# Two MLP products on one core: chunks issued in threes, alternately, instead of twelve and twelve

## The chip, the cores and the metric

The kernel runs on one NeuronCore of a Trainium2 chip. The metric is the device time of one execution in microseconds (us); the figure of the kernel before is the median of three runs. The profiled execution is one further run, taken by the hardware profiler.

## The reference, cut to what matters

```python
def _attn_ref(q, k, v, tau):              # (4, 8, 576, 64) each
    scores = scale * np.matmul(q, k.transpose(0, 1, 3, 2))
    thresh = np.max(scores, axis=-1, keepdims=True) - tau
    scores = np.where(scores >= thresh, scores, -1000000000.0)
    ...
    return np.matmul(attn, v)
def _moe_ref(x, w_in, w_out, s, b):       # x 2304 x 512, w_in 512 x 2048, w_out 2048 x 512
    r = np.maximum(x @ w_in, 0.0)
    g = s * (r * r) + b
    return g @ w_out
def _moe2_ref(x, w_in, w_out, alpha):
    h = x @ w_in
    g = np.maximum(h, 0.0) + alpha * np.minimum(h, 0.0)
    return g @ w_out
```

The output is the second MLP of the first MLP of the attention's output, all in fp32.

## The kernel before, in words

Attention comes first and takes about the first 336 us; the change does not touch it. It leaves its result, turned, in x_raw, as 4 chunks of 128 features by 2304 tokens.

**How an fp32 product is made.** Each operand is split into a high part that holds the bits the fp32r format keeps and a low part, the rest. `three` (lines 791 to 795) issues three matmuls into one accumulator: high by high, high by low, low by high. Their lines are 793, 794 and 795, and since all products go through this helper, the trace names them by their operands.

**The MLPs.** Each of the two goes over 6 token tiles of TOK = 384 tokens (NT = 6). The hidden layer of 2048 is cut into FC = 16 chunks of 128, the model dimension of 512 into DC = 4. For a tile, `up(j)` makes hidden chunk j: 4 times three matmuls of 384 columns (12) into h_bank[j % 2], with w_in as the stationary operand and x_hi or x_lo as the moving one. ACT and DVE turn the chunk into g_hi and g_lo (two buffers each, by j % 2). `down(j)` then multiplies it by chunk j of w_out. In the first MLP (`down1`) that is again 4 times three matmuls of 384 columns, w_out stationary, into four accumulator banks acc[0] to acc[3], one after another. In the second (`down2`) g is stationary and w_out moving, 3 times three matmuls of 512 columns (9), into acc[0] to acc[2]. Every matmul has its own weight load.

**The order on PE** is written out: SKEW = 2, so step j of a tile issues up(j) and then down(j - 2). A tile has 18 steps: steps 0 and 1 hold only an up, steps 2 to 15 both, steps 16 and 17 only a down. Ahead of its first matmul, `up(j)` waits until ACT has emptied the bank (r_ok, from j = 2 on) and for its weights (w_ok); in step 0, ahead of each of its four threes, for a chunk of x (x_ok). `down(j)` waits for g_lo (g_ok), for its weights, and for j = 0 until the accumulators have been copied out (acc_free in the first MLP, three y_ok in the second). The last matmul of an up counts up_done, the last of a down counts down_done.

**What follows an up.** First MLP, `square_relu` on ACT (lines 587 to 593) and DVE (735 to 743): ACT waits for up_done, writes act_r = relu (line 590); DVE squares and scales it (738); ACT writes g_hi (593) once the square is there and down_done says that down(j - 2) is through with this buffer; DVE writes g_lo (741), which releases down(j). Second MLP, `leaky` (595 to 602 and 745 to 752): ACT writes act_n and act_r (598, 599), DVE joins them (748), ACT writes g_hi (602), DVE g_lo (751). Each engine executes in the order written, chunk after chunk.

**Tile ends.** After chunk 15 ACT writes x_hi of the next tile in four pieces (line 517) and DVE x_lo (732); then, after the last down, the accumulators are copied out: in the first MLP into x_raw by ACT (607) and DVE (757), in the second into y_sb by ACT (647) and DVE (782), from where SP's queue stores them (423). Between the two MLPs PE waits for all copies (line 966).

**Weights.** The first MLP's w_in was loaded during attention. Its w_out is fetched by SP in chunks through four staging slots during its first tile, the weights of the second MLP during the first one's last tile. ACT writes their high parts (511), POOL the low parts (447, 450), in an order written out ahead (lines 222 to 231), and counts w_ok.

Of the kernel before, what the change touches and what calls it, by code (L numbers as in the profile page):

```python
# [32 lines left out]
P = 128  # L33
# [4 lines left out]
def attention_mlp_mlp(nc, q, k, v, tau, w_in1, w_out1, s, b, w_in2, w_out2, alpha, out):  # L38
# [14 lines left out]
    FC = DF // P  # L53
    DC = DM // P
    TOK = 3 * P
    NT = N // TOK
    SUB = TOK // P
# [6 lines left out]
    with ExitStack() as whole, ExitStack() as attention_memory:  # L64
        def sb(name, shape, dt=F32, where=whole):
            return where.enter_context(nc.sbuf_tensor(name, shape, dt))

        def sem(name):
            return whole.enter_context(nc.semaphore(name))


        win_hi = sb("win_hi", [P, DC, DF], F32R)
# [3 lines left out]
        win_lo = sb("win_lo", [P, DC, DF], F32R)  # L76
# [40 lines left out]
        x_hi = sb("x_hi", [P, DC, TOK], F32R)  # L117
        x_lo = sb("x_lo", [P, DC, TOK], F32R)
        wout_hi = sb("wout_hi", [P, FC, DM], F32R)
        wout_lo = sb("wout_lo", [P, FC, DM], F32R)  # L120
        g_hi = sb("g_hi", [P, 2, TOK], F32R)
        g_lo = sb("g_lo", [P, 2, TOK], F32R)
# [8 lines left out]
        h_bank = [psum[:, i, 0:TOK] for i in range(2)]  # L131
        alpha_bank = psum[:, 2, :]
        acc = [psum[:, 4 + c, :] for c in range(4)]
# [35 lines left out]
        w_ok = sem("w_ok")  # L169
        x_hi_ok = sem("x_hi_ok")  # L170
        x_ok = sem("x_ok")
        up_done = sem("up_done")
# [3 lines left out]
        g_ok = sem("g_ok")  # L176
        down_done = sem("down_done")
        acc_free = sem("acc_free")
        y_ok = [sem(f"y_ok{i}") for i in range(SUB)]
# [3 lines left out]
        def wait(eng, sm, value):  # L183

            if not (isinstance(value, int) and value <= 0):
                eng.wait_ge(sm, value)
# [41 lines left out]
        for j in range(FC + OUT2_LAG):  # L228
            WEIGHTS += [("in2", j)] if j < FC else []
            WEIGHTS += [("out2", j - OUT2_LAG)] if j >= OUT2_LAG else []  # L230
        STAGED = [m for m, (kind, _) in enumerate(WEIGHTS) if kind != "in1"]

        def split(kind, j):

            return WEIGHTS.index((kind, j)) + 1
# [48 lines left out]
        class Turn:  # L284


            def __init__(self, pair, number):
                _, i, self.tails = TURNS[number]
                self.pair, self.at = pair, pair * TURNS_PP + number
                self.early = number < TURNS_PP // 2  # L290
                self.i, self.count = i, pair * TPP + i
                self.head, self.q0 = i % 2, (i // 2) * P

        def turns_at(n0, l):

            for back in (l % POS, l % POS + POS):
                start = Use(n0, l - back)
                for number, (step, _, _) in enumerate(TURNS):
                    if start.inside and step == back:
                        yield Turn(start.pair, number)  # L300
# [489 lines left out]
        def _(pe):  # L790
            def three(dst, lhs, rhs, first, final):

                nc.tensor.matmul(dst, lhs[0], rhs[0], start=first, stop=False)  # L793
                nc.tensor.matmul(dst, lhs[0], rhs[1], start=False, stop=False)  # L794
                return nc.tensor.matmul(dst, lhs[1], rhs[0], start=False, stop=final)  # L795
# [124 lines left out]
            pe.wait_ge(const_in, 3 * DMA)  # L920
            nc.tensor.transpose(alpha_bank[:, 0:FC], alpha_rows[:], ident[0:FC, 0:FC]).then_inc(alpha_turned, 1)

            def up(tiles, j, weight):

                if j >= 2:
                    pe.wait_ge(r_ok, tiles * FC + j - 1)
                wait(pe, w_ok, weight)
                for c in range(DC):
                    if j == 0:
                        pe.wait_ge(x_ok, tiles * DC + c + 1)  # L930
                    lhs = [x[:, c, j * P:(j + 1) * P] for x in (win_hi, win_lo)]
                    rhs = [x[:, c, :] for x in (x_hi, x_lo)]
                    mm = three(h_bank[j % 2], lhs, rhs, c == 0, c == DC - 1)
                mm.then_inc(up_done, 1)

            def down1(i, j, weight):
                pe.wait_ge(g_ok, i * FC + j + 1)
                wait(pe, w_ok, weight)
                if j == 0:
                    pe.wait_ge(acc_free, (i + 1) * DC)  # L940
                for c in range(DC):
                    lhs = [x[:, j, c * P:(c + 1) * P] for x in (wout_hi, wout_lo)]
                    rhs = [x[:, j % 2, :] for x in (g_hi, g_lo)]
                    mm = three(acc[c][:, 0:TOK], lhs, rhs, j == 0, j == FC - 1)
                mm.then_inc(down_done, 1)

            def down2(i, j, weight):
                pe.wait_ge(g_ok, (i + NT) * FC + j + 1)
                wait(pe, w_ok, weight)
                if j == 0:  # L950
                    for sub in range(SUB):
                        pe.wait_ge(y_ok[sub], i + 1)
                for sub in range(SUB):
                    lhs = [x[:, j % 2, sub * P:(sub + 1) * P] for x in (g_hi, g_lo)]
                    rhs = [x[:, j, :] for x in (wout_hi, wout_lo)]
                    mm = three(acc[sub], lhs, rhs, j == 0, j == FC - 1)
                mm.then_inc(down_done, 1)

            SKEW = 2
            with pe.Fori(0, NT) as i:  # L960
                for j in range(FC + SKEW):
                    if j < FC:
                        up(i, j, split("in1", j))
                    if j >= SKEW:
                        down1(i, j - SKEW, split("out1", j - SKEW))
            pe.wait_ge(acc_free, (NT + 1) * DC)
            with pe.Fori(0, NT) as i:
                for j in range(FC + SKEW):
                    if j < FC:
                        up(i + NT, j, split("in2", j))  # L970
                    if j >= SKEW:
                        down2(i, j - SKEW, split("out2", j - SKEW))


# [25 lines left out]
```

## Time and profile before

| | |
|---|---|
| median of 3 runs | 1149.88 us (1149.60 to 1151.83) |
| profiled execution, its own time | 1150.09 us |
| its span, first to last instruction | 1148.3 us |
| PE busy | 1118.0 us, 97% of the span |
| DVE, ACT, POOL busy | 51%, 47%, 22% |
| one steady tile of the first MLP | 67.20 us |
| one steady tile of the second MLP | 66.70 us |

PE, DVE, ACT and POOL are the matmul, vector, scalar and GpSimd engines. A timeline line gives the start in us from the span's start, the duration in us, the engine, the line of the kernel, the operation, what it writes and reads, its shape, and in brackets how long the engine was idle before it and what ended that. A matmul is listed until its modelled end, some 0.34 us for 384 columns, while the next one starts already about 0.17 us after it; distances between starts are what a stream costs. PEld is the load of the stationary operand and PEclk the granted clock of PE.

### The profile page before, as it was taken

What the parts mean: (1) busy time and instruction counts of PE and PEld (TensorE: products, weight loads), DVE (VectorE), ACT (ScalarE), POOL (GpSimd) and SP (SyncE); (2) the same over time, 40 slices, a digit from 0 to 9 for tenths busy, and PEclk for the clock granted to TensorE, in tenths of its full rate; (3) what the DMA queues carried; (4) which work ended last, traced back from release to release, by engine and by line L of the source; (5) the groups of instructions that cost most, each with busy time, mean ns of one, the idle gap of its engine ahead of it and who ended that gap; (6) DMA issues with size and microseconds to landing.
All of it is one profiled execution on the core that took longest, in us unless ns stands there. A gap on an engine that the chain in (4) does not pass through costs nothing.

```text
span 1148.3 us, 20861 instructions
## 1 busy us (share of the span) xinstructions
PE 1118.0 (97%) x6457; PEld 987.4 (86%) x6457; DVE 581.8 (51%) x1159; ACT 534.5 (47%) x1018; POOL 255.1 (22%) x440
## 2 busy tenths in 40 slices
PE   6899999999999999999999999999999999999998
PEld 5666767666669999999999999899999999999997
DVE  6788999999955432423323345532323233232322
ACT  4676777777765432323223245533434333343432
POOL 3454555555557400000000025600000000000000
PEclk9999999999999999999999999999999999999999
DMA  6555556565502200000000004300000000000000
GB/s 155 137 137 133 141 126 148 124 144 129 130 11 74 65 0 0 0 0 0 0 0 0 0 27 128 100 2 1 27 0 27 0 27 0 0 27 0 27 0 27
DMA packets 100110, 59.64 MB, mean 52 GB/s; under 512 B 67040, under 2 KB 83440, under 8 KB 100080
## 3 DMA queue, kind: packets, MB, share of 16 engines
q1 hardware_dynamic: 100080, 59.28, 20.5%
q8 instruction: 13, 0.21, 0.1%
q14 instruction: 17, 0.14, 0.0%
HBM read 30.94 MB, written 4.72 MB: 31 GB/s over the span
## 4 chain that ended last, share of the span: by engine, by line
PE 91%; SPq 4%; issue 2%; DMA 1%; ACT 1%; DVE 1%; ACTq 0%; DVEq 0%
PE psum L793 24%; PE psum L795 24%; PE psum L794 24%; PE psum L899 6%; PE psum L815 4%; PE psum L872 4%; PE psum L817 2%; SPq L349 2%; PE psum L801 1%; PE psum L869 1%; SPq L325 1%; PE psum L880 1%; SPq L328 1%; DMA k_low_half<-k_lo 1%; ACT pt L544 0%
## 5 line engine op out<-in xcount | busy, mean ns | idle before, releaser
L793 PE MATMUL psum<-x_hi,win_hi 128*128 128x384 f32 x768 | 259.4, 338 | 3.0 <-DVE x_raw L757 2.7
L794 PE MATMUL psum<-x_lo,win_hi 128*128 128x384 f32 x768 | 259.0, 337 | 0.0
L795 PE MATMUL psum<-x_hi,win_lo 128*128 128x384 f32 x768 | 259.0, 337 | 0.0
L793 PEld LDWEIGHTS psum<-x_hi,win_hi 128*128 128x128 f32 x768 | 143.9, 187 | 6.9 <-issue 3.0
L794 PEld LDWEIGHTS psum<-x_lo,win_hi 128*128 128x128 f32 x768 | 143.9, 187 | 3.3
L795 PEld LDWEIGHTS psum<-x_hi,win_lo 128*128 128x128 f32 x768 | 143.9, 187 | 0.0
L748 DVE SCALAR_TENSOR_TENSOR act_r<-act_n,nalpha,act_r 128x384 f32<-128x384 f32 x96 | 59.4, 619 | 160.4 <-ACT act_r L599 160.4
L738 DVE SCALAR_TENSOR_TENSOR act_r<-act_r,s_c 128x384 f32<-128x384 f32 x96 | 84.9, 884 | 109.3 <-ACT act_r L590 109.3
L593 ACT ACTIVATE g_hi<-act_r,b_c 128x384 fp32r<-128x384 f32 x96 | 59.2, 617 | 150.3 <-PE psum L795 101.0
L795 PE MATMUL psum<-g_hi,wout_lo 128*128 128x384 f32 x384 | 128.6, 335 | 0.0
L793 PE MATMUL psum<-g_hi,wout_hi 128*128 128x384 f32 x384 | 128.3, 334 | 0.0
L794 PE MATMUL psum<-g_lo,wout_hi 128*128 128x384 f32 x384 | 128.3, 334 | 0.0
L665 DVE TENSOR_REDUCE negm<-psum 128x1 f32<-128x576 f32 x144 | 108.5, 754 | 33.2 <-PE psum L817 26.2
L469 POOL TENSOR_SCALAR ex<-ex,none_in,rinv 128x576 f32<-128x576 f32 x144 | 118.2, 821 | 24.0 <-DVE rinv L693 22.5
L741 DVE SCALAR_TENSOR_TENSOR g_lo<-act_r,b_c,g_hi 128x384 fp32r<-128x384 f32 x96 | 60.3, 628 | 124.6 <-ACT g_hi L593 124.6
L673 DVE SCALAR_TENSOR_TENSOR ex<-psum,thr,ex 128x576 f32<-128x576 f32 x144 | 116.2, 807 | 0.7 <-ACT ex L522 0.5
L522 ACT ACTIVATE ex<-psum,negm 128x576 f32<-128x576 f32 x144 | 107.4, 746 | 15.4 <-DVE negm L665 14.0
L794 PE MATMUL psum<-wout_lo,g_hi 128*128 128x512 f32 x288 | 112.9, 392 | 0.0
L795 PE MATMUL psum<-wout_hi,g_lo 128*128 128x512 f32 x288 | 112.8, 392 | 0.0
L793 PE MATMUL psum<-wout_hi,g_hi 128*128 128x512 f32 x288 | 112.4, 390 | 0.0
L899 PE MATMUL psum<-pt,raw_v 128*64 128x256 f32 (+1 forms) x640 | 109.2, 430 | 0.4 <-ACT x_raw L560 0.4
L751 DVE TENSOR_TENSOR g_lo<-act_r,g_hi 128x384 fp32r<-128x384 f32 x96 | 53.6, 559 | 105.1 <-ACT g_hi L602 105.1
(81 smaller groups left out, 1657.2 us busy)
## 6 DMA issues: line engine op xcount, KB each, us to landing
k_twice<-k_hi SPq DMA_DIRECT2D x64, 144.0 KB, 2.5
stage<-in_moe_w_out_dram SPq DMA_DIRECT2D x32, 256.0 KB, 2.6
k_low_half<-k_lo SPq DMA_DIRECT2D x32, 144.0 KB, 2.4
out_dram<-y_sb SPq DMA_DIRECT2D x18, 256.0 KB, 2.1
raw_q<-in_q_dram SPq DMA_DIRECT2D x32, 128.0 KB, 2.4
raw_k<-in_k_dram SPq DMA_DIRECT2D x32, 128.0 KB, 2.5
raw_v<-in_v_dram SPq DMA_DIRECT2D x32, 128.0 KB, 2.7
q_both<-q_hi SPq DMA_DIRECT2D x32, 128.0 KB, 2.3
```

Of the source, the lines that this page charges most:

```text
L469: nc.gpsimd.tensor_scalar(ex[r, t.i], ex[r, t.i], none_in[r, c], rinv[r, c], ALU.add, ALU.mult).then_inc(normed, 1)
L522: nc.scalar.activation(ex[r, t.i].rearrange("p (a c) -> p a c", a=2), t.wide[r, :, 0:HALF], ACT.Exp, bias=negm[r, t.col]).then_inc(exped, 1)
L593: nc.scalar.activation(g_hi[:, j % 2, :], act_r[:, j % 2, :], ACT.Identity, bias=b_c[:]).then_inc(g_hi_ok, 1)
L665: nc.vector.tensor_reduce(negm[r, t.col], t.wide[r, :, 0:HALF], AX.XY, ALU.max, negate=True).then_inc(maxed, 1)
L673: nc.vector.scalar_tensor_tensor(out=e, in0=t.wide[r, :, 0:HALF], scalar=thr[r, t.col], in1=e, op0=ALU.is_ge, op1=ALU.mult, accum_out=rsum ...
L738: nc.vector.scalar_tensor_tensor(out=r, in0=r, scalar=s_c[:], in1=r, op0=ALU.mult, op1=ALU.mult).then_inc(t_ok, 1)
L741: nc.vector.scalar_tensor_tensor(out=g_lo[:, j % 2, :], in0=r, scalar=b_c[:], in1=g_hi[:, j % 2, :].bitcast(F32), op0=ALU.add, op1=ALU.sub ...
L748: nc.vector.scalar_tensor_tensor(out=r, in0=act_n[:, j % 2, :], scalar=nalpha[:, j:j + 1], in1=r, op0=ALU.mult, op1=ALU.add).then_inc(t_ok, 1)
L793: nc.tensor.matmul(dst, lhs[0], rhs[0], start=first, stop=False)
L794: nc.tensor.matmul(dst, lhs[0], rhs[1], start=False, stop=False)
L795: return nc.tensor.matmul(dst, lhs[1], rhs[0], start=False, stop=final)
L899: mm = nc.tensor.matmul(o_bank[part, o_cols], raw_v[:, par, c, part], pt[:, h, c, cols], start=(c == 0), stop=(c == QT - 1))
```

## The change

A chunk index c becomes an argument of up, down1 and down2, and the loop over the four chunks moves outside them. In steps 2 to 15 PE now issues three matmuls of the up, three of the down, and so on four times. In the second MLP the down has only three such groups, so that its steps end with three matmuls of the up. Waits and counts stay at the first and the last three of each product. Nothing is added or removed, and the other engines' programs are as before.

```diff
@@ -920,56 +920,62 @@
             pe.wait_ge(const_in, 3 * DMA)
             nc.tensor.transpose(alpha_bank[:, 0:FC], alpha_rows[:], ident[0:FC, 0:FC]).then_inc(alpha_turned, 1)
 
-            def up(tiles, j, weight):
-
-                if j >= 2:
+            def up(tiles, j, weight, c):
+
+                if c == 0 and j >= 2:
                     pe.wait_ge(r_ok, tiles * FC + j - 1)
-                wait(pe, w_ok, weight)
-                for c in range(DC):
+                if c == 0:
+                    wait(pe, w_ok, weight)
+                if j == 0:
+                    pe.wait_ge(x_ok, tiles * DC + c + 1)
+                lhs = [x[:, c, j * P:(j + 1) * P] for x in (win_hi, win_lo)]
+                rhs = [x[:, c, :] for x in (x_hi, x_lo)]
+                mm = three(h_bank[j % 2], lhs, rhs, c == 0, c == DC - 1)
+                if c == DC - 1:
+                    mm.then_inc(up_done, 1)
+
+            def down1(i, j, weight, c):
+                if c == 0:
+                    pe.wait_ge(g_ok, i * FC + j + 1)
+                    wait(pe, w_ok, weight)
                     if j == 0:
-                        pe.wait_ge(x_ok, tiles * DC + c + 1)
-                    lhs = [x[:, c, j * P:(j + 1) * P] for x in (win_hi, win_lo)]
-                    rhs = [x[:, c, :] for x in (x_hi, x_lo)]
-                    mm = three(h_bank[j % 2], lhs, rhs, c == 0, c == DC - 1)
-                mm.then_inc(up_done, 1)
-
-            def down1(i, j, weight):
-                pe.wait_ge(g_ok, i * FC + j + 1)
-                wait(pe, w_ok, weight)
-                if j == 0:
-                    pe.wait_ge(acc_free, (i + 1) * DC)
-                for c in range(DC):
-                    lhs = [x[:, j, c * P:(c + 1) * P] for x in (wout_hi, wout_lo)]
-                    rhs = [x[:, j % 2, :] for x in (g_hi, g_lo)]
-                    mm = three(acc[c][:, 0:TOK], lhs, rhs, j == 0, j == FC - 1)
-                mm.then_inc(down_done, 1)
-
-            def down2(i, j, weight):
-                pe.wait_ge(g_ok, (i + NT) * FC + j + 1)
-                wait(pe, w_ok, weight)
-                if j == 0:
-                    for sub in range(SUB):
-                        pe.wait_ge(y_ok[sub], i + 1)
-                for sub in range(SUB):
-                    lhs = [x[:, j % 2, sub * P:(sub + 1) * P] for x in (g_hi, g_lo)]
+                        pe.wait_ge(acc_free, (i + 1) * DC)
+                lhs = [x[:, j, c * P:(c + 1) * P] for x in (wout_hi, wout_lo)]
+                rhs = [x[:, j % 2, :] for x in (g_hi, g_lo)]
+                mm = three(acc[c][:, 0:TOK], lhs, rhs, j == 0, j == FC - 1)
+                if c == DC - 1:
+                    mm.then_inc(down_done, 1)
+
+            def down2(i, j, weight, c):
+                if c == 0:
+                    pe.wait_ge(g_ok, (i + NT) * FC + j + 1)
+                    wait(pe, w_ok, weight)
+                    if j == 0:
+                        for sub in range(SUB):
+                            pe.wait_ge(y_ok[sub], i + 1)
+                if c < SUB:
+                    lhs = [x[:, j % 2, c * P:(c + 1) * P] for x in (g_hi, g_lo)]
                     rhs = [x[:, j, :] for x in (wout_hi, wout_lo)]
-                    mm = three(acc[sub], lhs, rhs, j == 0, j == FC - 1)
-                mm.then_inc(down_done, 1)
+                    mm = three(acc[c], lhs, rhs, j == 0, j == FC - 1)
+                if c == SUB - 1:
+                    mm.then_inc(down_done, 1)
 
             SKEW = 2
             with pe.Fori(0, NT) as i:
                 for j in range(FC + SKEW):
-                    if j < FC:
-                        up(i, j, split("in1", j))
-                    if j >= SKEW:
-                        down1(i, j - SKEW, split("out1", j - SKEW))
+                    for c in range(DC):
+                        if j < FC:
+                            up(i, j, split("in1", j), c)
+                        if j >= SKEW:
+                            down1(i, j - SKEW, split("out1", j - SKEW), c)
             pe.wait_ge(acc_free, (NT + 1) * DC)
             with pe.Fori(0, NT) as i:
                 for j in range(FC + SKEW):
-                    if j < FC:
-                        up(i + NT, j, split("in2", j))
-                    if j >= SKEW:
-                        down2(i, j - SKEW, split("out2", j - SKEW))
+                    for c in range(DC):
+                        if j < FC:
+                            up(i + NT, j, split("in2", j), c)
+                        if j >= SKEW:
+                            down2(i, j - SKEW, split("out2", j - SKEW), c)
 
 
 # ---- launch: one core; inputs and outputs as the reference has them ----
```

## Rows read from the trace of the kernel before

**Rows 1.** The page, parts 1 and 2: busy time by engine; granted clock in 40 slices.
```profile
PE 1118.0 (97%) x6457; PEld 987.4 (86%) x6457; DVE 581.8 (51%) x1159; ACT 534.5 (47%) x1018; POOL 255.1 (22%) x440
...
PEclk9999999999999999999999999999999999999999
```

**Rows 2.** Waits of PE, 360 to 1148 us: us in total, times, longest.
```profile
PE psum L793 <- DVE x_raw L757: 2.7, 1, 2.7
```

**Rows 3.** Windows, a steady tile of either MLP: length, busy (count) by engine, clock, DMA.
```profile
471.36:538.56 67.20, 67.20 (x386) 67.20 (x385) 22.80 (x38) 20.26 (x38) 0.00 (x0) 1.00 0.00 0
...
876.47:943.17 66.70, 66.70 (x337) 60.71 (x336) 21.49 (x37) 24.93 (x54) 0.00 (x0) 1.00 0.03 12
```

**Rows 4.** Timeline, start of a first-MLP tile: its matmuls 1 and 28, chunk 0's chain.
```profile
471.36 0.34 PE L793 MATMUL psum<-x_hi,win_hi 128*128 128x384 f32 x1
...
473.68 0.49 ACT L590 ACTIVATE act_r<-psum 128x384 f32<-128x384 f32 x1 [1.10 <-PE psum L795]
...
474.20 0.62 DVE L738 SCALAR_TENSOR_TENSOR act_r<-act_r,s_c 128x384 f32<-128x384 f32 x1 [1.40 <-ACT act_r L590]
...
475.51 0.62 DVE L741 SCALAR_TENSOR_TENSOR g_lo<-act_r,b_c,g_hi 128x384 fp32r<-128x384 f32 x1 [0.68 <-ACT g_hi L593]
...
476.13 0.34 PE L793 MATMUL psum<-x_hi,win_hi 128*128 128x384 f32 x1
```

**Rows 5.** Timeline, end of the tile before: chunk 15's relu, down 14's and 15's first matmuls.
```profile
465.31 0.49 ACT L590 ACTIVATE act_r<-psum 128x384 f32<-128x384 f32 x1 [1.41 <-PE psum L795]
...
467.20 0.33 PE L793 MATMUL psum<-g_hi,wout_hi 128*128 128x384 f32 x1
...
469.28 0.33 PE L793 MATMUL psum<-g_hi,wout_hi 128*128 128x384 f32 x1
```

**Rows 6.** Timeline, start of a second-MLP tile: its matmuls 1 and 28, chunk 0's chain.
```profile
809.76 0.34 PE L793 MATMUL psum<-x_hi,win_hi 128*128 128x384 f32 x1
...
812.05 0.49 ACT L598 ACTIVATE act_n<-psum 128x384 f32<-128x384 f32 x1 [0.79 <-PE psum L795]
...
814.16 0.56 DVE L751 TENSOR_TENSOR g_lo<-act_r,g_hi 128x384 fp32r<-128x384 f32 x1 [0.58 <-ACT g_hi L602]
...
814.48 0.34 PE L793 MATMUL psum<-x_hi,win_hi 128*128 128x384 f32 x1
```

**Rows 7.** Timeline, end of the tile before: chunk 15's act_n, first matmuls of down 14, 15.
```profile
803.83 0.49 ACT L598 ACTIVATE act_n<-psum 128x384 f32<-128x384 f32 x1 [1.52 <-PE psum L795]
...
805.68 0.39 PE L793 MATMUL psum<-wout_hi,g_hi 128*128 128x512 f32 x1
...
807.72 0.39 PE L793 MATMUL psum<-wout_hi,g_hi 128*128 128x512 f32 x1
```

**Rows 8.** Timeline of PE, two matmuls inside a down of the second MLP.
```profile
895.50 0.40 PE L794 MATMUL psum<-wout_lo,g_hi 128*128 128x512 f32 x1
895.74 0.40 PE L795 MATMUL psum<-wout_hi,g_lo 128*128 128x512 f32 x1
```

**Rows 9.** Start of the second MLP: the critical chain's issue time, first weight load, second matmul.
```profile
742.69 0.32 issue
...
743.00 0.19 PEld L793 LDWEIGHTS psum<-x_hi,win_hi 128*128 128x128 f32 x1 [3.00 <-issue]
...
743.28 0.34 PE L794 MATMUL psum<-x_lo,win_hi 128*128 128x384 f32 x1
```

**Rows 10.** Timeline, first MLP's last tile, chunk 15: relu and square.
```profile
734.11 0.49 ACT L590 ACTIVATE act_r<-psum 128x384 f32<-128x384 f32 x1 [0.35 <-PE psum L795]
...
734.64 1.64 DVE L738 SCALAR_TENSOR_TENSOR act_r<-act_r,s_c 128x384 f32<-128x384 f32 x1 [1.25 <-ACT act_r L590]
```

**Rows 11.** Timeline, first MLP's first tile: its matmul 28 and chunk 0's g_lo.
```profile
341.72 0.34 PE L793 MATMUL psum<-x_hi,win_hi 128*128 128x384 f32 x1
...
341.76 0.62 DVE L741 SCALAR_TENSOR_TENSOR g_lo<-act_r,b_c,g_hi 128x384 fp32r<-128x384 f32 x1 [0.69 <-ACT g_hi L593]
```

## The prediction

> **What bounds the kernel now.** I read the shares of the page first. PE is busy 97% of the span and its clock is full throughout [rows 1]; 1.0 is the 2.4 GHz level. The waits of PE in the MLP stretch come next: there is one, 2.7 us, where the second MLP begins [rows 2]. The table by windows shows a steady token tile of the first MLP as 67.20 us with PE busy for 67.20, one of the second as 66.70 with 66.70 [rows 3]. So both MLPs are a stream of matmuls with no hole, and the time is their number times their spacing. Other engines have room, but their latency only hides because PE has something else to do meanwhile. The change leaves every matmul and moves the moments at which PE asks and answers. So I need the spacings, and then the slack of each hand-over under the new order.
>
> **Spacings.** Call a matmul of the first product U, of the second D. In the first MLP 27 U take 471.36 to 476.13, 0.1767 us each [rows 4]; 12 D take 467.20 to 469.28, 0.1733 each [rows 5]. In the second, 27 U take 4.72 us, 0.1748 each [rows 6], 9 D take 2.04, 0.2267 each [rows 7]. A step of 24 in the first MLP follows from the tile: 67.20 less 24 U and 24 D leaves 58.80 for 14 steps, 4.20 each, and 12 U plus 12 D make 4.20. Its two switches, U to D and D to U, cost nothing. In the second, 66.70 less 24 U (4.20) and 18 D (4.08) leaves 58.42, 4.173 a step, against 4.138 from its parts: 0.035 too much. It shows as D gaps of up to 0.24 us between two matmuls of the same kind [rows 8], not at a switch.
>
> **The stream after the change.** Switches rise from 2 to 8 a step in the first MLP and from 2 to 6 in the second (its steps run U D U D U D U, so six U meet between steps). Bounds: in the first MLP none; in the second, were the 0.035 us the price of 2 switches, 4 more cost 0.07 a step, 84 steps: +5.9 us; were it a price of long runs of one kind, it goes: -2.9. I take 0, since the wide gaps lie inside a run.
>
> **Where the slack shrinks.** Per chunk j: the last U releases ACT (relu), DVE (square or leaky), ACT (g_hi), DVE (g_lo), and D(j) waits for g_lo. Before, D(j) began 12 U into step j+2, and U(j) ended halfway through its step. Now D(j) begins 3 U into the step, and U(j) ends 3 D before the step's end (first MLP) or at its very end (second). In mid-tile the chain has a whole step more, and I cost nothing there: g_lo is done 2.45 us (first) or 2.67 us (second) after relu starts (473.68 to 476.13; 812.05 to 814.72 [rows 4, 6]), and about 4.2 + 0.35 + 0.3 us (first) or 4.17 + 0.35 - 0.2 (second) is there. That cover is missing at two places of every tile, at its start (steps 0 and 1 have no D) and its end (steps 16 and 17 have no U).
>
> **Price of a late g_lo.** After the one hole of the trace, DVE's last copy ends at 742.69, the weight load starts at 743.00, the second matmul at 743.28 [rows 9]. The second starts 0.17 after the first effectively streams, so that one does at 743.11: 0.11 from load to streaming. The 0.32 of "issue" before the load holds a loop's start as well. For a wait that sits on the weight load I take 0.04, by which an operation follows its releaser on another engine (relu ends at 734.60, its square starts at 734.64 [rows 10]); for D(0), whose waits fall to PE's sequencer (g_ok, a weight, then the accumulators), 0.14 in the first MLP and, with three output semaphores, 0.24 in the second; bounds 0.04 and 0.32. A late g_lo thus costs its end plus 0.15 (D15), 0.25 or 0.35 (D0), less the moment at which D would have started.
>
> **D(0), tile start.** Steps 0 and 1 are U alone as before, so chunk 0's g_lo is ready at the same time, but D(0) is due after 27 U instead of 36. First MLP: g_lo ends 475.51 + 0.62 = 476.13, D(0) is due at 476.13 [rows 4]: stall 0.25. Five tiles: 1.25. The first tile, where POOL still splits weights and the DVE operations are longer, has g_lo at 342.38 and D(0) due at 341.72 [rows 11]: 0.91. Second MLP: 814.16 + 0.56 = 814.72 against 814.48 [rows 6], stall 0.59; six tiles: 3.5. Together 5.7 us (with waits at 0.04, 3.9; at 0.32, 7.3).
>
> **D(15), tile end.** D(14) fills step 16 and D(15) starts right after it, as before, but chunk 15's relu starts later. First MLP: relu now at 465.31 [rows 5]; its last U goes from 12th to 21st, which is 9 matmuls, 1.56 us, so relu 466.87, g_lo done 469.32, D(15) streams at 469.47 instead of 469.28: 0.19, five tiles 1.0. Second: act_n now at 803.83 [rows 7]; it moves behind nine D of 0.2306 (4.173 less 12 U, by 9), 2.07, to 805.90, g_lo done 808.57, D(15) at 808.72 instead of 807.72: 1.00, six tiles: 6.0. Behind the late g_hi stand the next tile's x_hi and x_lo on ACT and DVE; they end about 2 us after g_lo, and the tile's first U, itself later by the stall, takes them at 0.53 us intervals, so nothing. ACT and DVE copies out of the accumulators still end far ahead of D(0).
>
> **First MLP's last tile.** There PE waits anyway for DVE's chain (x_lo, copies) [rows 2, 9], so the stall of D(15) is swallowed and the shift of the chain counts. Relu 15 moves from 734.11 by 1.57. Its square then took 1.64 us beside POOL, against 0.62 elsewhere [rows 4, 10]; if it escapes that, the shift is 0.55. I take the middle, 1.1.
>
> DMAs and their queue move only with the tile's end, PE's instruction count is unchanged. **Sum:** 5.7 + 1.0 + 6.0 + 1.1 = 13.8 us on the profiled execution's 1150.09 us (span 1148.3): 1163.9. The median of the runs is 0.2 lower: 1163.7. A steady tile goes from 67.20 to 67.64 and from 66.70 to 68.29.
>
> **Rivals.** *(B) The stream gains.* U next to a D could take D's spacing. Per step the first MLP's 12 U at 0.1733 give 84 x 12 x 3.4 ns = 3.4 us, the second's 1.5, and its D at 0.2267 instead of 0.2306 2.9: together 7.8, so 1155.9. For it: [rows 4, 5] do show two spacings for equal shapes. Against it: in the steps of [rows 3] the sums leave no saving at a switch. *(C) The stream pays.* Each switch costs in the second MLP as bounded above, +5.9: 1169.6. Against it: the first MLP's switches are free. *(D) The other side, faster.* A matmul of 384 columns needs 160 ns at the 2.4 GHz of [rows 1] and one of 512 213.3; the stream pays 15, 15 and 17 ns more. If that surplus came from runs of products that share an operand and a bank, alternation would cut it: 2016 x 15 + 1008 x 14.8 + 756 x 17.3 ns = 58 us are at stake in the alternating steps, half of it gives 1163.7 - 29 = 1135, and from 24% of it (13.8 us) the stalls are outweighed. Against it: D of the first MLP change their bank every third matmul already and run at 0.1733 without a break, and no row has a smaller spacing for that size. The Trainium skill (TensorE: Matmul & The Clock Gate, Back-to-back issue gap) gives the start-to-start distance of a warm stream as N / 2.4 + 2.5 ns, 162.5 and 215.8 ns here; if alternation reached that, it would take back some 49 us, an estimate from that page, and end near 1115. The trace does not agree with it at any place, and I see nothing in the edit that would make it. *(E) It does not do what it says*: PE's order comes out as before, 1149.9. The trace shows matmuls in the order of the program, so little speaks for it.
>
> **Chances.** Forecast 0.74, B 0.09, C 0.09, D 0.05, E 0.03. Within the forecast the wait prices give -1.8 to +1.6 and the last tile's shift 0.5 either way, a mid-size stream change some 3: 1159 to 1167. The range must hold 8 in 10, so it reaches to B below and C above: 1155.5 to 1169.5. Slower by over 0.2% (2.3 us, about what a measurement of this kernel can tell) is A, B and C, 0.92; within it E, 0.03; faster D, 0.05.
>
> **What would show it.** The waits of PE should gain rows on DVE's g_lo, twice per tile, at 4.8 us from its start and 2.1 us before its end. A view counts as idle only what passes the modelled end of the last matmul, 0.17 less than the stall (0.34 against a spacing of 0.17), so for L741 some 5 waits of 0.1 us and one of 0.7, for L751 six of 0.4 and six of 0.8. In between PE should be without a hole and steps 4.20 and 4.17 us. The hole between the MLPs should be later relative to step 15 by 1.1. U and D spacings unchanged would refute B to D. I am wrong if steps in mid-tile change length, if the tiles grow without waits on g_lo, or if those waits are absent.

## The result, and the profile after

The changed kernel takes 1167.19 us in the median of 4 runs (1166.37 to 1168.49) against 1150.86 us of the kernel before in its 4 runs: ratio 1.0139, 95% interval 1.0124 to 1.0154. It is slower by 16 us, 1.4%. The profiled execution took 1166.37 us with a span of 1164.5, where before had 1150.09 and 1148.3. The forecast was 1163.7 for the median and 1163.9 for the profiled execution, 13.8 us more than the one before; the measured difference of the two profiled executions is 16.3.

The page still calls PE busy for 97% of the span, so the share alone would hide everything [rows 1]. The waits of PE do not. For the stretch of the MLPs (336 to 1164 us; us in total, times, longest) they are now

```profile
PE psum L793 <- DVE g_lo L751: 6.0, 12, 0.7
PE psum L793 <- POOL wout_lo L450: 3.0, 1, 3.0
PE psum L793 <- DVE g_lo L741: 0.6, 1, 0.6
PE psum L793 <- DVE x_lo L732: 0.4, 1, 0.4
```

Twelve waits on line 751 are two in each of the six tiles of the second MLP, as forecast. Line 741 has only the long wait of the first tile; the five of 0.1 us that were forecast beside it do not appear. The wait on x_lo is at the first tile's start, ahead of the window of [rows 2]; the kernel before has it too, with the same 0.4 us. The line on POOL is the border between the MLPs. POOL's operation happened to end last there; DVE's copies end at 748.09 and PE starts at 748.41, the same 0.32 us as before [rows 9].

The windows of the same two tiles as in [rows 3] (length, then busy time and count of PE, PEld, DVE, ACT, POOL, granted clock, DMA):

```profile
473.89:541.75 67.86, 67.86 (x385) 67.32 (x385) 22.78 (x38) 20.25 (x38) 0.00 (x0) 1.00 0.00 0
885.55:954.17 68.62, 67.62 (x337) 60.45 (x336) 21.50 (x37) 24.92 (x54) 0.00 (x0) 1.00 0.03 11
```

The first MLP's tile grew from 67.20 to 67.86 with PE "busy" throughout: each of its two stalls (0.23 and 0.21 us) is spread over two distances between starts, of 0.30 and 0.28 us, and both are shorter than the 0.34 us for which a matmul is listed. The second's grew from 66.70 to 68.62, 1.00 of it shown as idle; the six tiles lie between 68.35 and 68.76.

The timeline of the start of a second-MLP tile, which answers to [rows 6]:

```profile
887.83 0.49 ACT L598 ACTIVATE act_n<-psum 128x384 f32<-128x384 f32 x1 [0.77 <-PE psum L795]
...
889.93 0.56 DVE L751 TENSOR_TENSOR g_lo<-act_r,g_hi 128x384 fp32r<-128x384 f32 x1 [0.58 <-ACT g_hi L602]
890.06 0.34 PE L795 MATMUL psum<-x_hi,win_lo 128*128 128x384 f32 x1
...
890.73 0.47 PE L793 MATMUL psum<-wout_hi,g_hi 128*128 128x512 f32 x1 [0.34 <-DVE g_lo L751]
...
891.04 0.40 PE L794 MATMUL psum<-wout_lo,g_hi 128*128 128x512 f32 x1
```

The 27th matmul starts at 890.06, so down(0) was due at 890.23. The chain has the length it had (act_n to the end of g_lo, 2.66 us), g_lo ends at 890.49, the down's first matmul is listed at 890.73 and its second at 891.04. A spacing of 0.23 before that second, the first streams from 890.81: 0.32 after g_lo's end, 0.58 late. The forecast had 0.35 and 0.59.

The end of the tile before it answers to [rows 7]:

```profile
880.62 0.49 ACT L598 ACTIVATE act_n<-psum 128x384 f32<-128x384 f32 x1 [2.10 <-PE psum L795]
...
882.26 0.39 PE L795 MATMUL psum<-wout_hi,g_lo 128*128 128x512 f32 x1
...
882.73 0.56 DVE L751 TENSOR_TENSOR g_lo<-act_r,g_hi 128x384 fp32r<-128x384 f32 x1 [0.58 <-ACT g_hi L602]
883.35 0.50 PE L793 MATMUL psum<-wout_hi,g_hi 128*128 128x512 f32 x1 [0.70 <-DVE g_lo L751]
...
883.69 0.40 PE L794 MATMUL psum<-wout_lo,g_hi 128*128 128x512 f32 x1
```

Here act_n comes only when the step's last up is done. Down 14's last matmul starts at 882.26, down 15 was due 0.23 later, and streams at 883.46: 0.97 late.

The first MLP's tile shows the same two places in small ([rows 4, 5] before): g_lo of chunk 0 ends at 478.66 and down(0) follows 0.3 instead of 0.18 us after the matmul ahead of it, with a first gap of 0.28.

```profile
478.04 0.62 DVE L741 SCALAR_TENSOR_TENSOR g_lo<-act_r,b_c,g_hi 128x384 fp32r<-128x384 f32 x1 [0.69 <-ACT g_hi L593]
...
478.49 0.34 PE L795 MATMUL psum<-x_hi,win_lo 128*128 128x384 f32 x1
478.79 0.44 PE L793 MATMUL psum<-g_hi,wout_hi 128*128 128x384 f32 x1
...
479.07 0.34 PE L794 MATMUL psum<-g_lo,wout_hi 128*128 128x384 f32 x1
```

From the distances of the starts in the two traces, the stretch from the first MLP matmul to the last grew from 806.16 to 821.78 us, 15.62. Divided by whole steps (the growth of step 2 stands for down(0), that of steps 16 and 17 for down(15), the rest is the spacing), this gives:

| place | forecast | measured |
|---|---|---|
| down(0), first MLP, first tile | 0.91 | 0.91 |
| down(0), first MLP, five tiles | 1.25 | 1.21 |
| down(0), second MLP, six tiles | 3.5 | 3.4 |
| down(15), first MLP, five tiles | 1.0 | 1.1 |
| down(15), second MLP, six tiles | 6.0 | 6.1 |
| border of the MLPs | 1.1 | 0.5 |
| spacing of the stream | 0 | 2.3 |
| sum | 13.8 | 15.6 |

Counted by whole steps, the rows of the stalls also hold the wider spacing of the matmuls around a stall. If only the two distances at the start of each down are taken, the six stalls of down(15) in the second MLP are 0.94 to 0.97 us each, 5.7 together and not 6.1, all stalls with the border 12.7, and the spacing has 3.0.

The 2.3 us of spacing are not spread evenly in the second MLP. Steps 3 to 14 of two neighbouring tiles, same instructions and same addresses:

```profile
894.47:944.87 50.40, 50.40 (x253) 45.47 (x253) 14.14 (x24) 16.65 (x36) 0.00 (x0) 1.00 0.00 0
963.09:1013.25 50.16, 50.16 (x253) 45.45 (x253) 14.12 (x24) 16.67 (x36) 0.00 (x0) 1.00 0.00 0
```

The first takes 4.20 us a step, the second 4.18, and the six tiles take the two values in turn (before the change 4.17 on average, in every steady tile). So a tile settles on one of two spacings and keeps it; what decides between them is open.

The 0.6 us that the span grew beyond this lie ahead of the first MLP matmul, in the attention that the change leaves alone; over the runs of this study that matmul comes between 336.5 and 339.7 us.

### The profile page after: what moved, and what is told of

It reads as the page before. It is cut to its first block, busy times and chain, and to the rows that moved or that the text cites. A ratio compares the mean times of both kernels' runs of the same rounds, so it can differ in the third digit from the quotient of the medians.

```text
span 1164.5 us, 20861 instructions
## 1 busy us (share of the span) xinstructions
PE 1127.0 (97%) x6457; PEld 986.4 (85%) x6457; DVE 560.4 (48%) x1159; ACT 534.7 (46%) x1018; POOL 254.5 (22%) x440
## 4 chain that ended last, share of the span: by engine, by line
PE 87%; SPq 5%; issue 3%; ACT 2%; DVE 2%; DMA 1%; POOL 0%; ACTq 0%; DVEq 0%
PE psum L793 23%; PE psum L795 23%; PE psum L794 22%; PE psum L899 6%; PE psum L815 4%; PE psum L872 4%; SPq L349 3%; PE psum L817 2%; SPq L325 1%; PE psum L801 1%; PE psum L869 1%; PE psum L880 1%; SPq L328 1%; DVE act_r L748 1%; DVE g_lo L751 1%
## 5 line engine op out<-in xcount | busy, mean ns | idle before, releaser
L738 DVE SCALAR_TENSOR_TENSOR act_r<-act_r,s_c 128x384 f32<-128x384 f32 x96 | 63.7, 663 | 196.2 <-ACT act_r L590 196.2
L598 ACT ACTIVATE act_n<-psum 128x384 f32<-128x384 f32 x96 | 47.3, 492 | 188.1 <-PE psum L795 187.9
L590 ACT ACTIVATE act_r<-psum 128x384 f32<-128x384 f32 x96 | 47.2, 492 | 178.2 <-PE psum L795 178.2
L522 ACT ACTIVATE ex<-psum,negm 128x576 f32<-128x576 f32 x144 | 107.3, 746 | 15.6 <-DVE negm L665 14.2
L544 ACT COPY pt<-psum 128x512 f32<-128x512 f32 x128 | 74.9, 586 | 63.9 <-PE psum L872 63.0
```

Of the source, the lines that this page charges most:

```text
L522: nc.scalar.activation(ex[r, t.i].rearrange("p (a c) -> p a c", a=2), t.wide[r, :, 0:HALF], ACT.Exp, bias=negm[r, t.col]).then_inc(exped, 1)
L544: nc.scalar.copy(pt[:, t.head, 0:QT - 1, t.q0:t.q0 + P], turned.rearrange("p (c q) -> p c q", q=P)).then_inc(turned_out, 1)
L598: nc.scalar.activation(act_n[:, j % 2, :], h_bank[j % 2], ACT.Relu, scale=-1.0)
L738: nc.vector.scalar_tensor_tensor(out=r, in0=r, scalar=s_c[:], in1=r, op0=ALU.mult, op1=ALU.mult).then_inc(t_ok, 1)
```

## The experiments

My theory: the time is the missing cover of two chains per tile, plus a small price of the stream. The main rival: alternation makes every step dearer. "Stretch" below is the time from the first to the last start of an MLP matmul in the profiled execution, 806.16 us before and 821.78 after the change; it leaves out what attention varies by.

**Undo step 2, step 15, or both.** The two loops were written with a helper:

```diff
-                    for c in range(DC):
-                        if j < FC:
-                            up(i, j, split("in1", j), c)
-                        if j >= SKEW:
-                            down1(i, j - SKEW, split("out1", j - SKEW), c)
+            def step(j, first, second):
+                if j in WHOLE:
+                    for c in range(DC):
+                        first(c)
+                    for c in range(DC):
+                        second(c)
+                else:
+                    for c in range(DC):
+                        first(c)
+                        second(c)
```

with WHOLE = (2,), (15,) and (2, 15).

> The changed kernel, but step 2 of every tile issues its whole up and then its whole down, as before the change. Theory (the cover of chunk 0's chain is what is missing at a tile's start): D(0) is again due after 36 matmuls, the waits at a tile's start go, 5.5 us of the 16 come back: about 1161.5 us, and the waits on DVE's g_lo at a tile's end stay (6 in the second MLP of about 0.7 us). Rival (alternation makes every step dearer, evenly): one step of fourteen gives back 1.1 us, 1166, and a steady tile of the second MLP keeps over 68.2 us.

> The changed kernel, but step 15 of every tile issues its whole up and then its whole down. Theory: chunk 15's chain starts early enough again, the stalls ahead of D(15) go: 1.2 us in the first MLP, 6.1 in the second, 0.5 at the hole between the two, 7.8 together: about 1159.3 us, and the waits at a tile's start stay. Rival (every step dearer, evenly): 1.1 us back, 1166.

> The changed kernel, but steps 2 and 15 of every tile are whole; steps 3 to 14 alternate. Theory: no wait on g_lo is left, 13.3 us come back, and what stays is the wider spacing of the stream, 2.3 us by the trace of the changed kernel and 12/14 of it here, 2.0: about 1152.9 us, between the MLPs a hole of 2.7 us as before. Rival (every step dearer, evenly): 2.2 us back, 1165.

Measured against the kernel before on the same chip (median 1152.5 there): step 2 whole, 1161.6 us, ratio 1.0067 (1.0044 to 1.0090), stretch 818.3; step 15 whole, 1159.68 us, 1.0061 (1.0041 to 1.0081), stretch 813.7; both, 1152.95 us, 1.0003 (0.9990 to 1.0016), stretch 808.9. Waits of PE in the MLP stretch, step 2 whole:

```profile
PE psum L793 <- DVE g_lo L751: 4.1, 6, 0.7
```

step 15 whole:

```profile
PE psum L793 <- DVE g_lo L751: 1.9, 6, 0.3
PE psum L793 <- DVE g_lo L741: 0.6, 1, 0.6
```

and none on g_lo with both whole, whose tiles are

```profile
471.79:539.15 67.36, 67.36 (x386) 67.36 (x385) 22.77 (x38) 20.22 (x38) 0.00 (x0) 1.00 0.00 0
879.16:945.90 66.74, 66.74 (x337) 60.59 (x336) 21.47 (x37) 24.92 (x54) 0.00 (x0) 1.00 0.03 12
```

Each edit takes away exactly its six waits (and the long one of the first tile) and leaves the other's. Of fourteen alternating steps two carry nearly the whole loss. The stretch tells more than the medians of the two single edits: 8.1 us come back with step 15, and 3.4 with step 2, or 6.0 without a disturbance of 2.6 us that only that execution has at the border (below). What stays with both whole is 67.36 against 67.20 in the first MLP, 0.16 us over 12 steps, and 0.04 a tile in the second: 1.2 us in all, where 2.0 were expected. The steps of 4.20 us in the second MLP are gone here, all steady ones take 4.18.

**More cover, same order.** SKEW = 3 in place of 2, with WHOLE empty: all steps that have both products alternate.

> The changed kernel with every step alternating, but the down runs three steps behind its up instead of two. Nothing of the order within a step is undone; only the cover is longer by a step at a tile's start and by a down at its end. Theory (cover): D(0) is due after 39 matmuls, 6.9 us, D(15) two downs after the last up; all waits on g_lo go and the time is before's plus the wider spacing, 1153 us. A small wait on g_lo may stay at the tile's end, since g_hi of chunk 15 then waits for down 13 as before the change, with 0.4 us to spare. Rival (waits come with the alternation itself, or from contention for SBUF or PSUM): they stay, 1165 or so.

Measured: 1156.07 us, ratio 1.0024 (1.0012 to 1.0036), profiled execution 1153.84, stretch 810.0. The steady tiles:

```profile
472.67:540.04 67.37, 67.37 (x385) 67.37 (x385) 21.61 (x38) 18.78 (x38) 0.00 (x0) 1.00 0.00 0
880.02:946.77 66.75, 66.75 (x337) 60.59 (x336) 21.47 (x37) 24.03 (x54) 0.00 (x0) 1.00 0.03 12
```

Every step alternates here and no steady tile waits: the waits come from the cover, not from alternation. The median is 3 us above what I expected. The trace places 2.1 us of it, beyond the stream's spacing, in the first MLP's first and last tile, where POOL splits weights and the chain is longer, and 0.4 in the second's first; in those two of the first MLP PE waits twice on g_lo (0.8 us), and once on POOL's w_in (0.3). With the spacing (1.2) these amounts make up the 3.75 us by which the profiled execution, 1153.84 us, is above the one before the change. The median is 2.2 us above its profiled execution; that of the kernel before, 1152.5 beside it, is 2.4 above the profiled 1150.09.

**Less cover.** The down's three matmuls ahead of the up's in each turn of the loop.

> The changed kernel with the other order inside a step: three matmuls of the down first, then three of the up. This takes away more of the cover. Theory (cover): D(0) is due after 24 matmuls of a tile instead of 27, so each of its 12 waits grows by 3 x 0.176 = 0.53 us, together 6.4; in the first MLP the last up of step 15 ends three matmuls later, so D(15) of its tiles stalls 0.52 us longer, 2.6 in five tiles and up to 0.5 at the hole; in the second MLP the up ended with the step already (its last two threes are both ups), so D(15) stalls there stay at 1.0. Together 9.5 us: about 1176. Rival (the number of switches counts): they are as many, 1167.

Measured in one execution: 1178.69 us, stretch 831.9, of which 1.5 are the disturbance at the border. Without it the stretch grew by 8.6 us against the changed kernel, expected 9.5. The time is above the expected 1176 also because the first MLP matmul comes at 339.7 us, 2.2 later than in the changed kernel.

```profile
478.26:547.16 68.90, 67.94 (x385) 67.31 (x385) 22.79 (x38) 20.22 (x38) 0.00 (x0) 1.00 0.00 0
896.34:965.24 68.90, 67.38 (x337) 60.47 (x336) 21.48 (x37) 24.91 (x54) 0.00 (x0) 1.00 0.03 11
```

The first MLP's tile grew by 1.04 us, expected 0.53 + 0.52 = 1.05. In the second the gap ahead of down(0) grew from 0.66 to 1.19 and the one ahead of down(15) stayed at 1.07, both as expected; the 0.25 us that the tile does not show are its steps, which take 4.18 us here in every tile and 4.20 in the tile of the changed kernel that stands above.

**A shorter chain.** In the second MLP, with act_n left out, and so the negative branch of the activation:

```diff
-                nc.scalar.activation(act_n[:, j % 2, :], h_bank[j % 2], ACT.Relu, scale=-1.0)
...
-                nc.vector.scalar_tensor_tensor(out=r, in0=act_n[:, j % 2, :], scalar=nalpha[:, j:j + 1], in1=r,
+                nc.vector.scalar_tensor_tensor(out=r, in0=r, scalar=nalpha[:, j:j + 1], in1=r,
```

> The changed kernel, with a shorter chain in the second MLP: ACT's act_n operation is left out and DVE's joining operation reads act_r twice (the negative branch of the activation is left out of the computation). PE's work and order are those of the changed kernel. The chain is shorter by 0.39 us, the distance between the two ACT operations. Theory (each stall of the second MLP is the end of the chain less the moment at which D was due): each of its 12 stalls shrinks by 0.39, from 0.57 to 0.18 ahead of D(0) and from 1.02 to 0.63 ahead of D(15), 4.7 us together, about 1162.5; the first MLP's tiles are unchanged. Rival (PE's own order or its queue makes the stalls): they stay, 1167.

Measured in one execution: 1164.63 us with the disturbance at the border, stretch 818.1. The gap ahead of down(15) fell from 1.09 to 0.70 us and the one ahead of down(0) from 0.66 to 0.27, 0.39 each, as expected; a second-MLP tile is 67.58, the first MLP's 67.82. With nothing changed in PE's work or order the stalls moved by what the chain lost.

**Sixes instead of threes.** With steps 2 and 15 whole, `for c0 in (0, 2)`: two threes of the up, then two of the down.

> The kernel with steps 2 and 15 whole, and steps 3 to 14 alternating in sixes (six of the up, six of the down, twice) instead of threes. Theory (each switch between the products costs 2.2 ns in the first MLP, 13.3 ns over 6 more switches): 2 more switches than before the change give 4.4 ns a step, a first-MLP tile 67.25 us where threes gave 67.36 and before 67.20. Rival (the wide spacing is that of a mixed step, whatever the number of switches): 67.36 as with threes.

Measured in one execution: 1153.04 us, with the disturbance at the border.

```profile
472.17:539.37 67.20, 67.20 (x386) 67.20 (x386) 22.78 (x38) 20.27 (x38) 0.00 (x0) 1.00 0.00 0
879.03:945.82 66.79, 66.79 (x337) 60.49 (x336) 21.49 (x37) 24.90 (x54) 0.00 (x0) 1.00 0.03 12
```

Both guesses fail: neither 67.25 nor 67.36, but 67.20, the time without any alternation. So in the first MLP a switch has no price of its own, and a mixed step has none either; threes do something that sixes do not. In the second MLP sixes cost 0.08 us a tile (66.79 against 66.71), threes with both whole 0.04.

**Where the spacing comes from.** Two edits to the kernel before the change: the up's accumulators in other banks, and 64 free bytes ahead of x_hi.

```diff
-        h_bank = [psum[:, i, 0:TOK] for i in range(2)]
-        alpha_bank = psum[:, 2, :]
+        h_bank = [psum[:, 2 + i, 0:TOK] for i in range(2)]
+        alpha_bank = psum[:, 0, :]
```

```diff
+        pad = sb("pad", [P, 16])
         x_hi = sb("x_hi", [P, DC, TOK], F32R)
```

> The kernel before the change with the two accumulator banks of the up moved from 0 and 1 to 2 and 3 (the turned alpha goes to bank 0). It asks why U takes 0.1767 us and D of the same size 0.1733, and why the spacing depends on the order at all. If it is the banks, U falls to 0.1733 and the first MLP's tile from 67.20 to about 66.6 us; if it is not, the tile stays at 67.20.

> The kernel before the change with 64 bytes per partition left free ahead of x_hi, so that x_hi, x_lo, both halves of w_out, g_hi and g_lo stand 64 bytes further against the halves of w_in. If the spacing of U, or the pattern of the second MLP's steps (4.166 and 4.180 us in turn), comes from where the streamed and the loaded operand lie against each other, tile times change by tenths of a us; if not, they stay at 67.20 and 66.71.

The banks change nothing in the tiles (67.20 and 66.71; 1153.42 us in one execution, 2.8 of them the disturbance at the border). The pad does (1149.27 us in one execution, with 1.6 of the disturbance):

```profile
470.61:537.17 66.56, 66.56 (x386) 66.56 (x385) 22.78 (x38) 20.27 (x38) 0.00 (x0) 1.00 0.00 0
875.04:941.89 66.85, 66.85 (x337) 60.66 (x336) 21.50 (x37) 24.91 (x54) 0.00 (x0) 1.00 0.03 12
```

A first-MLP tile is 0.64 us shorter: 384 matmuls at 0.1733, so U takes exactly what D takes. A second-MLP tile is 0.14 longer. So the spacing depends on where operands lie in SBUF. The pad moves x, w_out and g, both against w_in and in their own addresses; that it is the streamed against the loaded operand is my reading, and no run separates it. Placement is not all of it either: the order (threes or sixes) and, in the second MLP, the tile (4.20 or 4.18 us a step) change the spacing at the same addresses.

**The border of the MLPs.** Several executions show this (timeline of PE, step 2 whole; then a window there, whose third number from the end is the granted clock):

```profile
746.03 0.68 PE L793 MATMUL psum<-x_hi,win_hi 128*128 128x384 f32 x1 [2.98 <-POOL wout_lo L450]
746.51 0.52 PE L794 MATMUL psum<-x_lo,win_hi 128*128 128x384 f32 x1
746.83 0.52 PE L795 MATMUL psum<-x_hi,win_lo 128*128 128x384 f32 x1
```

```profile
745.00:750.00 5.00, 3.97 (x12) 3.98 (x13) 0.70 (x2) 0.58 (x2) 3.42 (x3) 0.52 0.00 0
```

The matmuls are 0.320 us apart, 384 columns at 1.2 GHz, after PE had done nothing for 3 us. Seventeen of them cost 2.6 us here, ten 1.6 in the execution with both steps whole; in the profiled executions before and after the change the clock stayed full over the same hole. The length of the hole does not tell them apart: between the two starts around it lie 3.34 us in the changed kernel, with full clock behind it, and 2.99 with both steps whole. What PE waits for at the hole is the copying of all accumulators, which the second MLP's first up does not use. So, on the kernel before the change:

```diff
-            pe.wait_ge(acc_free, (NT + 1) * DC)
             with pe.Fori(0, NT) as i:
...
             def down2(i, j, weight):
...
                 if j == 0:
+                    pe.wait_ge(acc_free, (NT + 1) * DC)
                     for sub in range(SUB):
```

> The kernel before the change, with one wait moved: PE's wait for all copies out of the accumulators between the two MLPs stands ahead of the second MLP's down(0) instead of ahead of its first up, which reads only x_hi, x_lo and its weights. Expected: the hole of 2.85 us beyond the spacing goes almost whole (x_lo's first piece is ready ahead of the end of the last down, its last piece about when it is due), and with it the half clock that in some runs follows the hole and costs 1.6 to 2.8 us: 3 to 4 us faster than before, 1148.5 against 1152.5, ratio 0.997. Rival (x_lo, slowed by POOL's splits beside it, is what the first up waits for): the hole shrinks to 1 us or more and half of the gain stays out.

Measured: 1147.79 us (1147.46 to 1148.54) against 1152.25 (1149.87 to 1154.32), ratio 0.9964 (0.9950 to 0.9977). The waits of PE in the whole MLP stretch are one line of 0.4 us, and the window over the border has no hole and full clock:

```profile
740.00:745.00 5.00, 5.00 (x29) 4.68 (x28) 3.77 (x7) 3.88 (x9) 3.48 (x3) 1.00 0.14 52
```

The stretch is 803.5 us, 2.6 less than in an execution before without half clock. Its 5 executions lie within 1.1 us, the 9 of the kernel before beside it within 4.5. A second version also moved the x_hi pieces ahead of the last two weight casts:

> The kernel with the wait moved, and besides ACT writes the x_hi pieces of the second MLP ahead of the last two weight casts, so that x_lo escapes most of POOL's splits. Expected: the 0.3 us that the second MLP's first tile still has over the others shrinks to 0.1, 0.2 us in all, too little for the timing: 1147.7, no half clock at the border. Rival (the casts, now later, hold up POOL's split of w_out and with it a down): a wait on POOL of some tenths appears.

Measured: 1148.35 us, ratio 0.9974 (0.9964 to 0.9983), stretch 804.3. The further edit does not bring its 0.2 us: the second MLP's first tile is 67.82 us instead of 67.03, with a new wait of 0.5 us on g_lo at its down(0). I put that down to POOL's splits, now later and beside that chain, but no run separates it.

**All together.** Steps 3 to 14 alternating in threes, the pad, the moved wait.

> Three edits together: steps 3 to 14 alternate in threes (steps 2 and 15 whole), 64 bytes free ahead of x_hi, and PE's wait between the MLPs moved to the second one's down(0). Theory (the 13.3 ns a step that threes cost in the first MLP come from where streamed and loaded operands lie against each other, as the spacing of U did): with the pad a first-MLP tile is 66.56 us as without alternation, 0.8 less than the 67.36 of the same order without the pad; the second MLP stays between 66.7 and 66.9, the hole is gone; 1145 us, faster than the kernel before by 0.6%. Rival (the switches themselves cost, whatever the placement): a first-MLP tile of 66.72, 1 us more in all.

Measured: 1146.67 us (1145.28 to 1147.11) against 1152.73, ratio 0.9947 (0.9933 to 0.9960), stretch 802.1.

```profile
469.75:536.31 66.56, 66.56 (x386) 66.56 (x385) 22.78 (x38) 20.27 (x38) 0.00 (x0) 1.00 0.00 0
870.48:937.55 67.07, 67.07 (x337) 60.74 (x336) 21.49 (x37) 24.93 (x54) 0.00 (x0) 1.00 0.03 12
```

In the first MLP alternation in threes now costs nothing: with the pad the price of 0.16 us a tile is gone. The same edit removes it and the wider spacing of U, which speaks for one origin. In the second MLP threes and pad together give 67.07, more than either alone (66.74 and 66.85) and outside what I expected. By its ratio this is the fastest kernel of the study, though its interval (0.9933 to 0.9960) overlaps that of the moved wait alone (0.9950 to 0.9977), and alternation has no part in that: the pad alone gives the first MLP's 66.56 and a shorter second-MLP tile. The moved wait with the pad and the old order was not run; from the tiles, six times 0.22 us less, I estimate it about 1.3 us faster still.

## Why the prediction was right

**What bounds the kernel.** Right: 15.6 of the 16.3 us between the two profiled executions are in the MLP stretch, on PE's row, and 0.6 in the attention.

**Down(0) at a tile's start.** Right in place, number and size, 5.5 us against 5.7 by whole steps (5.3 by the stalls alone). Shown by undoing step 2 (its waits go, the others stay), by three matmuls less of cover (+0.53 each) and by a chain 0.39 us shorter in the second MLP (-0.39 each).

**Down(15) at a tile's end.** Right, 7.2 us in eleven tiles against 7.0 by whole steps (6.8 by the stalls alone). Shown by undoing step 15, by less cover (+0.52 in the first MLP, nothing in the second, as expected) and by the shorter chain (-0.39). This is the place that is easy to miss: in the down-only steps nothing was moved, only the chain that leads to them begins later.

**Price of a late g_lo.** The 0.11 us from weight load to streaming and the waits of 0.04, 0.14 and 0.24 gave the stalls within 0.06 us each.

**Border.** The mechanism was right (the chain's shift passes through DVE to PE), its size half of 1.1 us. The prediction had taken the middle between a square slowed by POOL and one that escapes it; it escaped:

```profile
741.08 0.62 DVE L738 SCALAR_TENSOR_TENSOR act_r<-act_r,s_c 128x384 f32<-128x384 f32 x1 [2.29 <-ACT act_r L590]
```

This is the square of [rows 10], 0.62 us instead of 1.64.

**The stream.** Here the sum was mis-sized: 0 taken, 2.3 us measured, about half in either MLP. "Its two switches cost nothing" was true for the old order, and the bound "in the first MLP none" was wrong. In the first MLP this price goes away with sixes and with 64 bytes of padding, so it hangs on order and placement together, of which no row of the old order could tell. The -2.9 to +5.9 of the second MLP did hold its 1.3. The forecast of the profiled execution came out 2.5 us short: 2.3 are this term and 0.6 the attention, less 0.6 at the border; what is left lies in the stalls and in rounding. Its median, 1163.7, is 3.5 below the measured one, which lies just above the 1159 to 1167 that the prediction gave for its own mechanism and inside its range.

**Rivals.** B (a gain), D (a large gain) and E fell; C was right in sign, at under half its size and for another reason: it priced the switches, and sixes show that in the first MLP a switch costs nothing. The rule of the Trainium skill that I weighed (TensorE: Matmul & The Clock Gate, Back-to-back issue gap) gives 162.5 ns for 384 columns, as the isolated gap of one matmul. Here, with a weight load for every matmul, the pad brought every matmul of the first MLP to 173.3, and none of these runs shows less as a steady spacing.

## What to carry to other kernels

On an engine without a hole, order only sets who is late next. Ask for each hand-over how much work lies between the last operation that feeds it and the first that needs it, and ask at the edges of the loop, where one of the two interleaved streams is missing: here 12 of 14 mixed steps cost about 2 us together, and the stalls that come from the first and the last are some 80% of the loss. If such an interleaving is wanted, keep the edge steps whole or add a step of distance. A wait belongs to the instruction that needs it: a barrier between phases, moved to its first true user, gave 0.36%, and the executions of that kernel lie closer together (1.1 us in 5 against 4.5 in 9).

## What the runs showed of the hardware that was not expected

Moving some operands by 64 bytes per partition changed the spacing of the first MLP's U from 0.1767 to 0.1733 us (2% of U's time, 0.64 us a tile), made an order that had cost 13 ns a step free, and made the second MLP's mix of 384 and 512 columns 0.14 us a tile dearer. At unchanged addresses that MLP's steps in threes took 4.20 us through some tiles and 4.18 through others. The Trainium skill (TensorE: Matmul & The Clock Gate, Step-by-step: what each phase is for) says that loading the next weights does not take read bandwidth from the running matmul, since PE reads SBUF through two ports. No run here measures bandwidth or leaves the loads out, so none tests that sentence; what they show is that a stream with a load beside every matmul keeps a spacing that depends on placement and order, and whether the loads have a part in it stays open.

After the same hole of about 3 us on PE the granted clock stayed full in 4 of the 11 profiled executions that have it and was 1.2 GHz afterwards in 7, for 1.5 to 2.8 us of loss. In the kernels without the hole none of three profiled executions showed it there.
